# Left-over count read ahead of GpSimd's last sends, final waits moved to SyncE

## The diff under test

GpSimd reads the count in the loop over tiles, ahead of the send of tile 38 (of 0 to 39), rather than behind all sends. Its waits for the landing of all sends move into the branch that runs only where the count is over zero. SyncE gets the same two waits at the end of its program, behind its own branch on the count. The other engines keep their program.

```diff
-        def left_tiles(eng, step):
-
+        def left_count(eng):
             eng.wait_ge(left_done, 1)
-            n = eng.value_load(more_i[0:1, 2, 0:1], min_val=0, max_val=MORE - 1)
+            return eng.value_load(more_i[0:1, 2, 0:1], min_val=0, max_val=MORE - 1)
+
+        def left_tiles(eng, step, count=None, first=None):
+
+            n = left_count(eng) if count is None else count
             with eng.If(n > 0):
+                if first is not None:
+                    first()
                 with eng.Fori(0, n) as r:
                     step(r)
...
             left_tiles(sp, load_left)
 
+            for u in range(2):
+                sp.wait_ge(scattered[u], 16 * scatters(ALL, u))
+
...
             for m in range(TILES, ALL):
+                if m == ALL - 2:
+                    count = left_count(pool)
...
-            for u in range(2):
-                pool.wait_ge(scattered[u], 16 * scatters(ALL, u))
-            left_tiles(pool, left_rows)
+            def added():
+
+                for u in range(2):
+                    pool.wait_ge(scattered[u], 16 * scatters(ALL, u))
+
+            left_tiles(pool, left_rows, count, added)
```

## What the kernel has to compute

```python
def reference(**kwargs):
    attn_out = _attn_ref(...)          # 4 batches, 8 heads, 576 rows, 64 wide, sliding window of 64
    x = attn_out.transpose(0, 2, 1, 3).reshape(2304, 512)
    x = _moe_ref(x=x, ...)             # sigmoid(x @ w_gate) * (x @ w_val) @ w_out
    return _moe2_ref(x=x, ...)

def _moe2_ref(x, w_gate, w_noise, noise, w1, w2):   # 8 experts, two per row
    ...                                # noisy logits, top two, their softmax weights
    for e in range(E):
        for k in range(2):
            mask = top2[:, k] == e
            h = np.maximum(x[mask] @ w1[e], 0.0)
            out[mask] += top2_w[mask, k, None] * (h @ w2[e])
```

## Where the time went without the edit

| what | us |
|---|---|
| median of 3 executions | 1008.01 |
| lowest, highest | 1006.02, 1008.7 |
| the profiled execution's own time | 1006.3 |
| its span in the trace | 1004.6 |
| TensorE busy | 985.9 (98%) |
| VectorE, ScalarE, GpSimd busy | 438.2, 366.8, 337.9 |

### One profiled run, no edit

The page is one execution under the profiler, slowest core; times in us unless marked ns, Lnnn a source line. Parts: engine busy times, 40 slices in busy tenths (PEclk is TensorE's granted clock), DMA queues, the critical chain, the costliest instruction groups (busy, mean ns, idle before and its releaser), DMA issues. The chain is left out here.

```text
span 1004.6 us, 18621 instructions
## 1 busy us (share of the span) xinstructions
PE 985.9 (98%) x7173; PEld 894.3 (89%) x7173; DVE 438.2 (44%) x1207; ACT 366.8 (37%) x906; POOL 337.9 (34%) x317
## 2 busy tenths in 40 slices
PE   8999999999999999999999999999999999999994
PEld 7999898989989898999999899898898989898983
DVE  5663353452544345263445434443534434444410
ACT  6543343334324333431344433433434333343410
POOL 3880022120211213020012324573827273745211
PEclk9999999999999999999999999999999999999998
DMA  7654253242524324240234251773636464564312
GB/s 244 204 176 123 83 158 106 74 132 85 148 85 124 109 72 139 85 116 23 105 95 149 37 143 34 188 163 78 155 84 149 96 156 112 138 134 110 57 19 35
DMA packets 82970, 113.55 MB, mean 113 GB/s; under 512 B 19264, under 2 KB 45888, under 8 KB 82880
## 3 DMA queue, kind: packets, MB, share of 16 engines
q1 hardware_dynamic: 69104, 84.76, 28.6%
q0 software_dynamic: 13344, 27.05, 13.6%
q10 hardware_dynamic: 432, 0.52, 0.2%
HBM read 83.52 MB, written 28.77 MB: 112 GB/s over the span
## 5 line engine op out<-in xcount | busy, mean ns | idle before, releaser
L896 PEld LDWEIGHTS bank<-xr,wr 128*128 128x128 f32 x2592 | 325.0, 191 | 9.6 <-issue 0.8
L896 PE MATMUL bank<-xr,wr 128*128 128x256 f32 x2592 | 327.7, 283 | 0.4 <-issue 0.4
L997 PE MATMUL bank<-wr 128*128 128x256 f32 (+1 forms) x1536 | 223.7, 306 | 0.6 <-DVE wr L1573 0.4
L997 PEld LDWEIGHTS bank<-wr 128*128 128x128 f32 x1536 | 221.3, 190 | 2.1 <-DVE wr L1573 0.7
L717 POOL DMA_INDIRECT arena<-x_rows,shared x120 | 130.3, 1086 | 143.5 <-DVE v_nat L1560 95.3
L913 PE MATMUL bank<-wr,hr 128*128 128x512 f32 x648 | 174.9, 405 | 0.0
L1182 ACT ACTIVATE arena<-bank 128x256 f32<-128x256 f32 x108 | 41.2, 382 | 264.5 <-PE bank L896 264.4
L913 PEld LDWEIGHTS bank<-wr,hr 128*128 128x128 f32 x648 | 113.8, 188 | 26.9 <-issue 5.8
L1444 DVE SCALAR_TENSOR_TENSOR arena<-arena,bank 128x256 f32<-128x256 f32 x108 | 45.4, 420 | 208.1 <-ACT arena L1182 201.9
L1013 PE MATMUL bank<-wr 128*128 128x512 f32 (+1 forms) x576 | 133.1, 391 | 0.0
L1013 PEld LDWEIGHTS bank<-wr 128*128 128x128 f32 (+1 forms) x576 | 104.9, 183 | 24.7
(11 more groups left out here) (143 smaller groups left out, 738.4 us busy)
## 6 DMA issues: line engine op xcount, KB each, us to landing
arena<-moe_w SPq DMA_DIRECT2D x40, 512.0 KB, 3.9
arena<-moe_w SPq DMA_DIRECT2D x96, 128.0 KB, 5.0
p_rows<-arena SPq DMA_DIRECT2D x28, 256.0 KB, 2.1
v_nat<-p_rows SPq DMA_DIRECT2D x112, 64.0 KB
arena<-gv SPq DMA_DIRECT2D x12, 512.0 KB, 4.0
out<-zeros POOLq DMA_DIRECT2D x20, 256.0 KB, 3.2
x_rows<-arena SPq DMA_DIRECT2D x9, 512.0 KB, 4.4
arena<-v SPq DMA_DIRECT2D x34, 128.0 KB, 3.4
```

The lines of the kernel that those rows point to most:

```text
L896: mm = pe.matmul(o, gv_w[:, f, w, kk], xr[:, g % 2, x, kk], start=(m + kk + n == 0), stop=(kk == KC - 1 and n == 2), skip_group_check=True)
L997: mm = pe.matmul(ps_h[u % 2][:, 0:n], w1_r[e % 2][:, a, kk, f * P:(f + 1) * P], xT[p][:, b, kk, 0:n], start=(kk + x == 0), stop=(kk == KC ...
```

## A guess before measuring

TensorE was taken to bound the time up to 990.8 us, then a chain through the last send's landing and GpSimd's ending. Removing 2.1 us and about 1 us of fetch gave 1008.0 - 3.2 = 1004.8 us, between 1003.0 and 1006.8.

## Measured

Change in run time: -0.39%.

| what | before | changed |
|---|---|---|
| median of 6 executions, us | 1007.95 | 1003.79 |
| lowest, highest, us | 1006.02, 1008.7 | 1003.16, 1005.11 |
| ratio, 95% interval | | 0.9961 [0.9949, 0.9974] |
| the profiled execution, its span, us | 1006.3, 1004.6 | 1003.16, 1001.5 |
| TensorE busy, us | 985.9 | 987.3 |

What follows compares the result with a forecast made beforehand.

Steps and rivals of the forecast that it cites:

- The end is a chain behind TensorE's last product: After 990.8 us: ScalarE weights the last tile until 991.55, GpSimd issues the last send 992.30 to 993.85, landing near 997.2.
- Read and branch lie in the chain and leave it.: Behind the last landing, GpSimd's wait, count read and branch take 2.1 us up to the fetch; the change removes them.
- The fetch of instructions costs another 1 us of its own.: Behind GpSimd's branch, near 999.3: fetching its code takes about 1 us of the 5.3 that follow, also removed.
- The other 4.3 us stay, since SyncE is the last engine then.: At the program's end: some 4.3 us remain behind the landing, as engines end together and SyncE is last.
- a long ending of GpSimd: At GpSimd's program end: if its own ending is long, up to 3.3 us more could hide behind the send's flight.
- The early read is what frees the path.: Ahead of tile 38's send: the read costs nothing in a 3.94 us pause, so branch and fetch start at 993.85.
- The strongest way to the other side: At SyncE's end: the packet is SyncE's or another engine's; tail stays 7.4 us plus slower wake, giving 1008.5 us.

## Afterwards

### Why the prediction was right in its range, and wrong in its main term

The main cause of the gain is that GpSimd's closing DRAIN, the last step of its program before all engines meet, no longer begins behind the landing of the last send. It is 5.8 us long. Before, it began at 998.6 us of a span of 1004.6, after the landing at 997.2 and 1.4 us of wake, read and branch. Now most of it runs beside the last send's flight. What it is worth: 3.35 us from the end of the send's issue (993.85) to the landing (997.2), and the 1.4 us behind the landing, together the 4.7 us by which the tail, from the start of the last send to the end of the span, is shorter. The medians moved by 4.2 us, and the profiled executions by 3.1: the one before had reached its last send 1.6 us earlier, by a difference that arose in the first 22 us. With only the wait moved from GpSimd to SyncE, and the read left behind the last send, the kernel took 1003.64 us, as fast as the whole change at 1003.79. With read and branch early and the wait still on GpSimd it took 1006.75.

- **The end is a chain behind TensorE's last product; the last send lands 4.9 us after its start.** Right: with the change the last send again starts 1.4 us after ScalarE's last tile began, and lands after 4.8 us.
- **Read and branch lie in the chain and leave it.** Right, and over-sized. The prediction put 2.1 us on them, measured up to the packet of instructions; the sequencer's records give 1.4 us from the landing to the start of the DRAIN. With only the read made early these fell to 0.6 us, and the tail shrank by 0.9 us (1007.39 us, against 1008.14 before, an interval that still holds no change).
- **The fetch of instructions costs another 1 us of its own.** Wrong. The packet of instructions does belong to the branch over the left-over code, as with that code left out it was gone. But GpSimd's next step had begun 0.7 us ahead of the packet (998.6 against 999.3), and with the packet gone the ending took 5.75 us, with it 5.81. The Trainium skill, "Runtime: NRT & Kernel Launch", section "Instruction fetch mechanics", says that a taken branch whose target is not in the pages held forces a fetch before execution goes on; the trace shows a fetch behind the branch, but none that execution waited for.
- **The other 4.3 us stay, since SyncE is the last engine then.** This is the step that failed. The prediction read the 5.3 us behind the packet as an ending shared by all engines, but for 1 us of fetch. They are GpSimd's alone: SyncE's closing DRAIN takes 7 ns and ScalarE's 8 ns. And SyncE is not last: in the changed kernel it was through at 999.0 us and waited until 1001.4. With read and branch early, but GpSimd waiting for the landing, the tail was 11.0 us, against 12.3 before and 7.6 with the change: 3.4 us of the gain hang on which engine waits. The prediction named a long ending of GpSimd as the way to a larger gain, up to 3.3 us more, but left it out of its sum. With it the sum is 1.4 + 3.35 = 4.7 us instead of 2.1 + 1.0 = 3.2 us. The missing term of 3.35 us was made up for in part by 1.7 us too much for read and fetch, which leaves a gain too small by 1.5 us on the tail (3.2 against 4.7) and by 1.0 us on the medians (4.2). That the time fell into the range owes something to luck: two errors of opposite sign.
- **The early read is what frees the path.** It is worth nothing in the change. Where GpSimd does not wait for the landing, its sequencer reads and branches while the engine is still issuing the last send, and both are over before it: tails of 7.5 us with the late read, 7.6 with the early one. Where GpSimd does wait, the early read is worth the 0.9 us.
- **The strongest way to the other side, that SyncE would pay for a late fetch behind its waits.** It did not happen: from SyncE's wake to the end of its DRAIN are 0.3 us (998.7 to 999.0).

The Trainium skill, "VectorE: DVE Perf Modes", section "The DRAIN you can't avoid", tells of DRAINs of about 12 ns on all five engines, from the parts that the runtime puts ahead of a kernel and behind it. Set beside the DRAINs that close this kernel, SyncE's and ScalarE's agree, with 7 and 8 ns. TensorE's took 2977 ns, as it began before the last product was over. GpSimd's does not agree, with 5748 to 5811 ns on an engine that had already waited for its last send to land. The measurement decides here.

What is left open: of what the 5.75 us consist, and whether they depend on the indirect sends that GpSimd issued. No run here had a GpSimd program without them. A DRAIN at the start of the program, before any send, is on record in the kernel before, and took 0.18 us beside the fills of four small constants, so not every DRAIN of GpSimd is long:

```profile
L1745 POOLq DRAIN  x1: 182/182/182, 0.4 to 0.4; - x1
```

Whether the sends made the last one long, or something else in between, is not shown.

That SyncE's wait costs nothing was not tried by taking the wait away; it rests on the trace, where SyncE is done 2.4 us ahead of GpSimd. The closing DRAIN also bounds what is left of the tail: 1.55 us of issue, 5.8 us of DRAIN and 0.2 us of meeting give the 7.6 us.

### What to carry to other kernels

In this kernel the rule was: let the engine whose closing is slow do its last work and end; put the wait for what it sent on an engine that closes in nanoseconds. To find such a case, look behind the last busy row at the sequencers' records of the program's end, engine by engine: a tail without busy work may be a single instruction, and which engine holds it decides what can be hidden. A register read that followed an issue without a wait cost nothing here (tails of 7.5 us with the late read, 7.6 with the early one), and the same read behind a wait for a landing cost 0.9 us.

### What was not expected of the hardware

- GpSimd's closing DRAIN takes 5.75 to 5.81 us when nothing is in flight, and ends 5.8 us behind the issue of the last indirect send when it begins beside it (it then shows 6.18 or 7.04 us). It does not begin its 5.75 us at the landing: in the changed kernel the 3.2 us from the end of the issue to the landing lie inside it, and it ends 5.8 us behind the issue all the same.
- GpSimd's sequencer runs ahead of its engine. A read from memory (0.51 us), register work (0.20 us) and a branch (0.05 us) ran beside a send of 1.55 us (994.2 to 995.1, the send 994.36 to 995.91), in the kernel with the late read.
- The branch over the left-over code on GpSimd brings a packet of instructions about 1 us later (998.1 to 999.3 before, 993.7 to 994.9 with the change, 993.9 to 994.8 with read and branch early and the wait still on GpSimd), and nothing here waited for it: the DRAIN began 0.5 us behind the branch in the first two.
